# Values by channel with v stationary, the state's part in the same bank by quarters of the array, and a transpose back by token

## The diff under test

`values` makes v the stationary operand and `probs` the moving one, so that the result has channels on partitions and tokens in columns. Two heads at a time write the two halves of the partitions. `inter` makes the state stationary and moves q, which GpSimd has multiplied by the decay of each token (`fade`); it opens the accumulation in the bank of the values, and `values` adds to it. The four heads of a step use four pairs of row half and column half. The decays for this are stored to memory once and loaded back, broadcast over 40 partitions, for each chunk (`load_fade`). ACT copies the sum to `yt_sb` (`lift`), four transposes bring it back by token (`unturn`), and DVE copies it to `y_sb` in `combine`, without the scaling and the addition. The order of the steps is changed to suit, heads are put in another order on the host, `FILL` goes from 3 to 1, and the products of constants at the start from 8, 4, 4 and 4 to 5, 3, 3 and none.

```diff
-FILL = 3
+FILL = 1
...
 def steady_chunk(b, c):
 
     steps = []
     if c > 0:
-        steps += [("inter", b, c)]
+        steps += [("inter", b, c), ("values", b, c)]
         if c < NC - 1:
-            steps += [("scores", b, c + 1), GAP, ("update", b, c), ("grow", b, c)]
+            steps += [("update", b, c), ("lift", b, c), ("grow", b, c)]
             steps += [("keep", b, c + 1), ("wv", b, c + 1)] if c < NC - 2 else []
-        steps += [GAP, ("values", b, c, 0), ("values", b, c, 1)]
+            steps += [GAP, ("scores", b, c + 1)]
+        else:
+            steps += [("lift", b, c)]
     later = at_chunk(b, c + PRING)
+    exps = [on("decay", later, part) for part in range(QUARTERS)]
     if c == NC - 1:
-        return steps + [("combine", b, c)] + [s for part in range(QUARTERS) for s in on("decay", later, part)]
-    steps += [GAP, ("weigh", b, c + 1, 0), ("weigh", b, c + 1, 1), GAP, ("combine", b, c)]
-    steps += on("decay", later, 0) + on("decay", later, 1) + [GAP, ("finish", b, c)]
-    steps += on("decay", later, 2) + on("decay", later, 3) + [GAP]
-    return steps
+        return steps + exps[0] + exps[1] + exps[2] + exps[3]
+    steps += [GAP, ("unturn", b, c), ("combine", b, c)] + exps[0] + exps[1]
+    steps += [GAP, ("weigh", b, c + 1, 0), ("weigh", b, c + 1, 1)] + exps[2] + exps[3] + [GAP, ("finish", b, c), GAP]
+    return steps + ([("fade", b, c + 2)] if c + 2 < NC else []) + [GAP]
 
 
 def head_chunk(c):
 
     steps = []
     later = at_chunk(0, c + 1)
-    if c > 0:
-        for half in range(2):
-            steps += on("decay", later, 2 * half) + on("decay", later, 2 * half + 1)
-            steps += [("mask_probs", 0, c + 1, half)] if c < NC - 1 else []
+    if c == 0:
+        return [("scores", 0, 1), ("values", 0, 0), ("lift", 0, 0), ("rows", 0, 2), ("open", 0, 0), ("columns", 0),
+                ("wv", 0, 0), ("fade", 0, 1), ("weigh", 0, 1, 0), ("weigh", 0, 1, 1), ("update", 0, 0), ("grow", 0, 0),
+                ("keep", 0, 1), ("wv", 0, 1), ("copy_u", 0)]
+    for half in range(2):
+        steps += on("decay", later, 2 * half) + on("decay", later, 2 * half + 1)
+        steps += [("mask_probs", 0, c + 1, half)] if c < NC - 1 else []
     steps += [("scores", 0, c + 1)] if c < NC - 1 else []
-    if c == 0:
-        steps += [("columns", 0), ("weigh", 0, 1, 0), ("weigh", 0, 1, 1), ("values", 0, 0, 0), ("values", 0, 0, 1)]
-        return steps + [("open", 0, 0), ("rows", 0, 2), ("wv", 0, 0), ("update", 0, 0), ("grow", 0, 0), ("keep", 0, 1),
-                        ("wv", 0, 1), ("copy_u", 0)]
-    steps += [("combine", 0, c - 1)]
+    steps += [("unturn", 0, c - 1), ("combine", 0, c - 1)]
     steps += [("z", 0, c - 2, c - 1)] if c > 1 else []
-    steps += [("rows", 0, c + 2)] if c + 2 < NC else []
-    steps += [("update", 0, c)] if c < NC - 1 else []
-    steps += [("inter", 0, c)]
+    steps += [("inter", 0, c), ("values", 0, c), ("lift", 0, c), ("finish", 0, c - 1)]
     if c < NC - 1:
-        steps += [("weigh", 0, c + 1, 0), ("weigh", 0, c + 1, 1)]
-    steps += [("finish", 0, c - 1)]
-    if c < NC - 1:
-        steps += [("grow", 0, c)]
+        steps += [("fade", 0, c + 1), ("weigh", 0, c + 1, 0), ("weigh", 0, c + 1, 1), ("update", 0, c), ("grow", 0, c)]
     if c < NC - 2:
         steps += [("keep", 0, c + 1), ("wv", 0, c + 1)]
+    steps += [("rows", 0, c + 2)] if c + 2 < NC else []
     if c == 2:
         steps += [("open", 0, 1), ("split_v", 0)]
     if c >= 3:
         steps += [("split_w", 0, 2 * c - 6), ("split_w", 0, 2 * c - 5)]
     if c == NC - 1:
-        steps += [("open", 1, 0)]
-    return steps + [("values", 0, c, 0), ("values", 0, c, 1)]
+        steps += [("open", 1, 0)] + [s for part in range(QUARTERS) for s in on("decay", at_chunk(0, c + 2), part)]
+    return steps
 
 
...
+        def channels(half, p):
+
+
+            k, j = divmod(p, 2)
+            return ps_y[lanes(half ^ k, DV), k, j * P:(j + 1) * P]
+
+
+        by_token = ps_y[:, :, YT:2 * YT].rearrange("p k (h n) -> p k h n", n=P // 2)[:, :, :, 0:DV]
...
+            def load_fade(b, c):
+
+                for half in range(2):
+                    h0 = b * H + half * PAIRS
+                    sp.dma_start(faded[lanes(half), fade_slot(b, c)],
+                                 fades_dram[h0:h0 + PAIRS, c - 1:c].rearrange("h a t -> a h t").broadcast_to(
+                                     (D, PAIRS, P))).then_inc(fade_in[fade_slot(b, c)], 16)
+
+            def at_fade(b, c):
+
+                if c < NC:
+                    return b, c
+                return (b + 1, c - NC + 1) if b + 1 < B else None
+
+            def reload_fade(b, c):
+
+                if at_fade(b, c + FRING):
+                    sp.wait_ge(inter_made, b * (NC - 1) + c)
+                    load_fade(*at_fade(b, c + FRING))
...
+            sp.wait_ge(decays_made, 1)
+            sp.dma_start(fades_dram.rearrange("h c t -> h (c t)"), decays_sb[:, 0:(NC - 1) * P]
+                         ).then_inc(fades_out, 16)
             load_o(0, 0)
             load_qk(0, 2)
             load_kv(0, 2)
+            sp.wait_ge(fades_out, 16)
+            sp.wait_ge(faded_cleared, 1)
+            for c in range(1, 1 + FRING):
+                load_fade(0, c)
...
+            def fade(b, c):
+
+                n = b * (NC - 1) + c - 1
+                at = slice(0, lanes(1).stop)
+                pool.wait_ge(fade_in[n % FRING], 32 * (n // FRING + 1))
+                qk_arrived(pool, b, c)
+                pool.tensor_tensor(faded[at, n % FRING], faded[at, n % FRING], qk[at, c % RING, 0], ALU.mult
+                                   ).then_inc(q_faded, 1)
...
+                elif kind == "lift":
+                    act.wait_ge(valued, b * NC + a[0] + 1)
+                    act.activation(yt_sb[:, :, :], ps_y[:, :, 0:YT], ACT.Copy).then_inc(lifted, 1)
...
-            def values(b, c, half):
+            def values(b, c):
                 kv_arrived(pe, b, c)
                 if (b, c) == (0, 0):
 
 
                     pe.wait_ge(g_cols_made, 2)
-                pe.wait_ge(weighed, b * (2 * NC) + 2 * c + half + 1)
-                if half == 0 and (b, c) != (0, 0):
-
-
-                    pe.wait_ge(y_made, b * NC + c)
+                elif c == 0:
+                    pe.wait_ge(y_made, b * NC)
+                pe.wait_ge(weighed, b * (2 * NC) + 2 * c + 2)
                 for p in range(PAIRS):
-                    hd = half * PAIRS + p
-                    last = pe.matmul(ps_y[:, half, p * DV:(p + 1) * DV], probs[:, c % PRING, hd], v_cols(c, hd),
-                                     start=True, stop=True)
+                    for half in HALVES[p // 2]:
+                        hd = half * PAIRS + p
+                        last = pe.matmul(channels(half, p), v_cols(c, hd), probs[:, c % PRING, hd],
+                                         start=(c == 0 and p % 2 == 0), stop=(p % 2 == 1))
                 last.then_inc(valued, 1)
 
             def inter(b, c):
+
+
                 pe.wait_ge(state_made, b * (NC - 1) + c)
+                pe.wait_ge(q_faded, b * (NC - 1) + c)
+
+
                 pe.wait_ge(y_made, b * NC + c)
-                for p in range(PAIRS):
-                    for half in range(2):
-                        last = pe.matmul(ps_y[:, half, YC + p * DV:YC + (p + 1) * DV],
-                                         qk[lanes(half), c % RING, 0, p], state[lanes(half), c % SRING, p],
-                                         start=True, stop=True)
+                for j in range(2):
+                    for p in (j, 2 + j):
+                        for half in HALVES[p // 2]:
+                            last = pe.matmul(channels(half, p), state[lanes(half), c % SRING, p],
+                                             faded[lanes(half), fade_slot(b, c), p], start=(j == 0), stop=False)
                 last.then_inc(inter_made, 1)
+
+            def unturn(b, c):
+
+                pe.wait_ge(lifted, b * NC + c + 1)
+                for k in range(2):
+                    for j in range(2):
+                        last = pe.transpose(ps_y[:, k, YT + j * P:YT + (j + 1) * P], yt_sb[:, k, j * P:(j + 1) * P],
+                                            ident[:, :])
+                last.then_inc(unturned, 1)
...
-            fill(8, ps_y[:, 1, :])
+            fill(4, ps_y[:, 0, :])
+            fill(1, ps_y[:, 1, :])
             pe.wait_ge(ident_in_sb, 16)
             pe.wait_ge(gate_step, 4)
             turn_g(range(1))
             pe.wait_ge(gate_step, 5)
             rows(0, 0)
             scores(0, 0)
-            fill(4, ps_y[:, 1, :])
+            fill(3, ps_y[:, 1, :])
             pe.wait_ge(gate_step, 7)
             pe.wait_ge(g_cols_made, 1)
             turn_g(range(1, NC))
-            fill(4, ps_y[:, 1, :])
+            fill(3, ps_y[:, 1, :])
             pe.wait_ge(gate_step, 9)
             rows(0, 1)
-            fill(4, ps_y[:, 1, :])
...
```

(107 more changed lines are left out.)

## What the kernel has to compute

```python
for t in range(S):
    m_new = np.maximum(f_gate[:, :, t] + m, i_gate[:, :, t])
    f_stab = np.exp(f_gate[:, :, t] + m - m_new)
    i_stab = np.exp(i_gate[:, :, t] - m_new)
    C = f_stab * C + i_stab * outer(v[t], k[t])     # 40 x 40 per head
    n = f_stab * n + i_stab * k[t]
    h_tilde = C @ q[t];  nq = n @ q[t]
    y[t] = sigmoid(o_gate[t]) * h_tilde / max(|nq|, 1)
x = y as (batch, token, 320)
u = x + (U @ V applied over tokens)
out = u + relu(u @ w_ch1) @ w_ch2                   # 320 -> 1280 -> 320
```

## Where the time went without the edit

| what | before |
|---|---|
| median of three runs | 417.84 us |
| the profiled execution's own time | 417.68 us |
| its span in the profile | 416.0 us |
| TensorE busy | 403.9 us (97%) |
| DVE busy | 193.3 us (46%) |
| ACT busy | 147.4 us (35%) |
| GpSimd (POOL) busy | 74.4 us (18%) |
| mean granted TensorE clock | 0.934 |

### Its profile

How to read it: one execution, slowest core, us unless ns; L and a number is a source line. 1 busy time by engine, 2 the same in 40 slices (tenths; PEclk the granted TensorE clock), 3 DMA queues, 4 the chain that set the end, 5 groups by cost and what they waited for, 6 DMA issues and landing times.

```text
span 416.0 us, 7543 instructions
## 1 busy us (share of the span) xinstructions
PE 403.9 (97%) x3093; PEld 371.1 (89%) x3093; DVE 193.3 (46%) x393; ACT 147.4 (35%) x349; POOL 74.4 (18%) x101
## 2 busy tenths in 40 slices
PE   8999999999899999999999999999999999899997
PEld 6878877889899998889999998899999989799997
DVE  6433454647743646354553654364535353432320
ACT  3725433616542437023370463143434201221210
POOL 3333431311222203012112112111211010000000
PEclk9955665599999999999999999999999999999999
DMA  6553562942234423431334227042020000000001
GB/s 188 189 171 118 165 253 66 295 164 92 77 97 160 135 86 111 147 93 53 126 109 149 95 76 241 32 126 80 24 85 17 2 16 17 16 2 32 17 0 49
DMA packets 16266, 41.31 MB, mean 99 GB/s; under 512 B 2584, under 2 KB 6024, under 8 KB 16104
## 3 DMA queue, kind: packets, MB, share of 16 engines
q1 hardware_dynamic: 16232, 40.83, 30.7%
HBM read 36.72 MB, written 4.01 MB: 98 GB/s over the span
## 4 chain that ended last, share of the span: by engine, by line
PE 93%; DVE 4%; issue 1%; ACT 1%; POOL 0%; DVEq 0%; POOLq 0%
PE ps_y L717 12%; PE ps_mlp L822 9%; PE ps_mlp L824 8%; PE ps_mlp L823 8%; PE ps_mlp L803 7%; PE ps_scores L700 7%; PE ps_mlp L804 6%; PE ps_mlp L805 6%; PE ps_y L726 6%; PE ps_mlp L768 4%; PE ps_mlp L809 3%; PE ps_mlp L808 3%; PE ps_y L649 3%; PE ps_mlp L670 3%; PE ps_update L743 2%; PE ps_mlp L789 2%
## 5 line engine op out<-in xcount | busy, mean ns | idle before, releaser
L602 ACT ACTIVATE h_hi<-ps_mlp 128x384 fp32r<-128x384 f32 x80 | 39.0, 488 | 127.6 <-PE ps_mlp L809 127.6
L822 PE MATMUL ps_mlp<-w_down_hi,h_hi 128*128 128x320 f32 x240 | 77.1, 321 | 1.9 <-DVE w_down_lo L1020 1.5
L1004 DVE SCALAR_TENSOR_TENSOR h_lo<-ps_mlp,h_hi 128x384 fp32r<-128x384 f32 x80 | 43.7, 549 | 71.4 <-ACT h_hi L602 71.4
L823 PE MATMUL ps_mlp<-w_down_lo,h_hi 128*128 128x320 f32 x240 | 73.8, 308 | 0.0
L824 PE MATMUL ps_mlp<-w_down_hi,h_lo 128*128 128x320 f32 x240 | 73.8, 308 | 0.0
L803 PE MATMUL ps_mlp<-ut_hi,w_up_hi 128*128 128x384 f32 x160 | 56.6, 354 | 1.0 <-DVE u_rows L993 0.9
L804 PE MATMUL ps_mlp<-ut_lo,w_up_hi 128*128 128x384 f32 x160 | 53.9, 337 | 0.0
L805 PE MATMUL ps_mlp<-ut_hi,w_up_lo 128*128 128x384 f32 x160 | 53.8, 336 | 0.0
L717 PE MATMUL ps_y<-kv,probs 128*128 128x41 f32 x384 | 51.6, 299 | 0.0
L717 PEld LDWEIGHTS ps_y<-kv,probs 128*128 128x128 f32 x384 | 51.3, 212 | 0.4
L822 PEld LDWEIGHTS ps_mlp<-w_down_hi,h_hi 128*128 128x128 f32 x240 | 45.0, 187 | 4.2 <-DVE w_down_lo L1020 1.8
(11 more groups left out here) (83 smaller groups left out, 520.7 us busy)
## 6 DMA issues: line engine op xcount, KB each, us to landing
qk<-qk_heads SPq DMA_DIRECT2D x24, 448.0 KB, 4.1
g_max<-gate_rows SPq DMA_DIRECT2D x18, 512.0 KB, 4.6
kv<-kv_rows SPq DMA_DIRECT2D x24, 324.0 KB, 4.5
o_sb<-o_rows SPq DMA_DIRECT2D x8, 480.0 KB, 5.3
out<-out_sb SPq DMA_DIRECT2D x24, 160.0 KB, 1.8
scratch<-w_up SPq DMA_DIRECT2D x6, 320.0 KB, 5.3
scratch<-w_down SPq DMA_DIRECT2D x1, 1600.0 KB, 6.9
v_raw<-v_mix SPq DMA_DIRECT2D x1, 384.0 KB, 4.6
```

The costliest lines, as they stand in the source:

```text
L602: act.activation(out_ap, in_ap, func).then_inc(mlp_hi, 1)
L822: pe.matmul(o, h_hi[:, m, ts], w_down_hi[:, m], start=(m == 0), stop=False)
L823: pe.matmul(o, h_hi[:, m, ts], w_down_lo[:, m], start=False, stop=False)
L1004: dve.scalar_tensor_tensor(out=h_lo[:, m], in0=bank(use, BT), scalar=0.0, in1=h_hi[:, m].bitcast(F32), op0=ALU.max, op1=ALU.subtract).then ...
```

## Timing with the edit

New time over old: 0.964, so faster.

The changed kernel took 404.06 us, the median of four runs (401.9 to 408.17), against 417.77 us before; the ratio is 0.964 with a 95% interval of 0.955 to 0.973.

What follows compares the result with a forecast made beforehand. TensorE was taken to set the end. 10 us less over 18 chunks of the last three batches and 2 us in the first batch gave 418 - 12 = 406 us; 1 us for new waits made 407, range 397 to 417.

Steps and rivals of the forecast that it cites:

- without overlap by columns: Slower case: column halves do not overlap, values about 1.94 us, state's part 0.97, a chunk 0.7 us longer, about 431 us.
- the 2 us gained and the 1 us lost: 2 us gained in the first batch from fewer filling products; 1 us added for new waits in the fixed order.
- the columns moved, 128 for 41: With v stationary, each value product sends 128 columns where it sent 41, but two heads can share the array by column halves.
- The values: Value products on TensorE, per steady chunk: from 1.71 us to 0.97, two heads sharing the array by column halves.
- The state's part: State products on TensorE, per chunk: from 1.02 us to 0.70 on four quarters, counted over 18 chunks.
- The transposes: Four added 128x128 transposes on TensorE per chunk: 0.51 us, as nine took 1.14.
- new waits: Waits that the fixed order of steps would add: 1 us on the whole kernel.
- ACT's copy, GpSimd's product and the loads: The new copy, product and broadcast loads have other TensorE work to hide behind; no time counted.
- 10 - 1 = 9 us: 0.55 us less per chunk, 10 us over 18 chunks of the last three batches; 1 us added for new waits.
- DVE was not what bounds the steady batches: DVE is busy less than half of either stretch, so what the change takes from it is worth little by itself.
- the removed filling products: First batch, two of three go from each group: nine groups lose 8 to 9 us, most returns as waits, 2 us gained.

## Afterwards

### Why the prediction was right, and where its reasons were not

The forecast was 407 us (397 to 417); 404.06 us was measured.

**The main cause.** The products of values and state now run side by side. A single instruction is hardly shorter: in the kernel before, the value instructions started every 112 ns, and in the changed kernel they start every 109 ns on each column half of the array. But now two heads do so at once, one on either half, and a chunk's 16 instructions take 1.00 us in place of 1.71. Of the state's part four instructions start together in place of two, and it takes 0.58 us in place of 1.02. In the three steady batches (from the first batch's token mix to the last one's) the time falls from 263.40 to 254.42 us, 9.0 of the 13.7 us that the whole kernel gained (417.77 to 404.06 us). That the side-by-side running is the cause is shown by the order alone. With every product, copy and transpose of the change in place, and only the issue order altered so that one column half comes after the other, the second half starts 0.47 us late, the values take 1.48 us, the steady batches 263.53 us, and the kernel 413.7 us. The lost part of the overlap is worth 9.1 us, as much as the whole steady gain.

**The first batch.** The other 4 us lie in the first batch, whose token mix starts at 80.07 us instead of 84.04. With the halves in turn it starts at 79.90 us, so the alternation is not what gained them. What did is open.

**With no overlap at all.** The prediction feared that without overlap by columns the values would cost 1.94 us, the state's part 0.97, and the kernel 431 us. No run shows this case: with the halves in turn the trace still has both column halves at work in the middle of each block of values, and all four quarters in the state's part. An estimate from the trace is eight more lengths of 109 ns for a chunk's values and four for its state's part, 0.87 and 0.44 us. Over the 18 and 15 chunks that have them this makes 22 us, and on top of 404 us the kernel would take about 426 us, more than before the change. So the fear was near its size. (Its own 431 us left out the 2 us gained and the 1 us lost that the forecast counted elsewhere, and counted the state's part for 18 chunks.)

**What an instruction lasts for.** The prediction counted the columns moved, 128 for 41, and gave no reason why a product with a third of the columns had taken as long. The reason is the stationary operand. With only 64 of the 128 stationary columns left in the kernel before, the value instructions started every 58 ns instead of 112, the values fell from 1.71 to 1.06 us and the state's part from 1.02 to 0.66. With 128 columns moved the stationary width did not count: 41 and 64 stationary columns gave 1.48 and 1.51 us with the halves in turn. So the swap put 128 moved columns in the place of 128 stationary ones, at nearly the same price for each instruction, and what it gave was the narrow stationary operand that fits into one column half. The page "TensorE: Matmul & The Clock Gate" of the Trainium skill, section "LDWEIGHTS (loading the stationary operand)", puts a load at its number of columns divided by 1.2, in ns, whatever the rows; an estimate from it is 107 ns for 128 columns and 53 ns for 64. The trace nearly agrees: the starts are 112 and 58 ns apart, and over a whole block an instruction took 107 ns (1.71 us / 16) and 66 ns (1.06 us / 16).

**The terms.** The values were put at 0.97 us and took 1.00 in the chain. The state's part was put at 0.70, between one and a half of its old cost, in the belief that four quarters overlap; they did, with 16 instructions under way in a quarter of a microsecond where there were 10 before, and it took 0.58. It was also counted for 18 chunks where only 15 have it. The transposes were the largest miss: put at 0.51 us, 9.2 us over 18 chunks, they took 0.44 in the chain and 6.5 us in all. Together the products saved 13.2 us in the steady batches, where 9.9 were forecast.

**The waits.** One microsecond was allowed for new waits; 4.2 us were lost outside the blocks that the change touches. That ACT's copy, GpSimd's product and the loads hide behind TensorE held, but the transposes back of a batch's last chunk stand behind other products, DVE starts its copy 4.7 us after the values instead of 0.1, and the token mix waits for the rows, 3.3 us in the three batches. The two misses nearly cancel, by luck: 13.2 - 4.2 = 9.0 us, beside 10 - 1 = 9 us forecast.

**DVE and the fills.** That DVE was not what bounds the steady batches held: the kernel before with a copy in place of DVE's scaling and addition took 263.75 us there, no less than with them. Of the removed filling products the prediction said that most would come back as waits, and counted 2 us of gain. All of it came back, as far as can be told: with the old ones put back the changed kernel reached the token mix of the first batch at 79.28 us, with the few at 80.07, and took 406.6 us in all (404.56 to 410.17). That the first batch gained 4 us beside the 2 forecast is therefore luck. TensorE has 11.5 us of gaps there from 20 to 84 us, and a granted clock of 0.95 where the kernel before had 0.57; how the gain splits between products and clock was not isolated.

**Swap and halves.** The page "TensorEngine Tiling (Array Packing)" of the Trainium skill, section "Performance Considerations", advises to swap stationary and moving operand and to use two column tiles where the moved side has at most 64 columns. This case's trace agrees: 41 columns were moved before, and values took 1.71 us before and 1.00 us after.

### What to carry to other kernels

Where few columns are moved past a wide stationary operand, look at the stationary width first. Swapping the operands makes the stationary side narrow, and here the gain came from running the narrow products side by side, not from shorter ones; it must pay for the way back, a copy and transposes. Issue such products so that neighbours lie on different column halves; here the order alone decided 9 us of 404. A run with an altered order need not take the overlap away: count in the trace how many instructions are under way at once before reading such a run as the case without overlap. Price such a change by block from TensorE's timeline, count the chunks that really hold each block, and look for which consumer the new order has made late.

### What was not expected of the hardware

TensorE did not start these products in the order of the program. With the halves in turn the program has the 16 instructions of the values (L783) before those of the update (L824), yet two of the update start before the last three of the values, while one column half still has values to do and the other is free:

```profile
114.08 1.22 PE L783 MATMUL ps_y<-probs,kv 128*41 128x128 f32 x13
115.03 0.27 PE L824 MATMUL ps_update<-wv,kv 128*40 128x41 f32 x2
115.13 0.38 PE L783 MATMUL ps_y<-probs,kv 128*41 128x128 f32 x2
```

The granted clock in the rows and the length of products did not always agree. From 20 to 45 us the changed kernel's row says 1.00:

```profile
20.00:45.00 25.00, 23.06 (x193) 17.51 (x191) 7.26 (x18) 9.21 (x22) 10.43 (x17) 1.00 0.61 196
```

yet its chain has these scores there:

```profile
39.66 2.01 PE ps_scores L766 x16
```

The same 16 instructions took 1.09 us at 129.84 us. In the kernel before they took 2.01 us at a granted clock of 0.50 (its chain, then its row):

```profile
60.95 2.01 PE ps_scores L700 x16
```
```profile
60.00:64.00 4.00, 4.00 (x21) 2.52 (x19) 2.58 (x7) 2.02 (x5) 2.40 (x3) 0.50 0.68 198
```

So in this kernel the length of a known product was the surer sign of the clock. Widening the stationary operand from 41 to 64 columns cost nothing that can be measured (254.4 and 254.8 us in the steady batches).
